# Expert weights loaded into reused memory: first weights issued when h is ready, second weights when the expert is done

### Which function is being tuned?

```python
# _moe_ref: x is (2304, 512), slot_input (8, 4, 512)
slot_input = (d.T @ x).reshape(E, S_per_e, D)
for e in range(E):
    h = np.maximum(slot_input[e] @ w1[e], 0.0)
    slot_out[e] = h @ w2[e]
x = c @ slot_out.reshape(n_slots, D)
# _moe2_ref
h = x @ w_in            # 512 x 2048
g = h - np.tanh(h)
return g @ w_out        # 2048 x 512
```

### Which lines change?

The second argument is new: the semaphore `h_full`, which counts the finished `up(e)`. The first weight of expert 5, 6 or 7 is issued once `up` of expert 0, 1 or 2 is done, the second weight once its `down` is done. The first weight of the next expert now stands ahead of the second weight of the one before. The order of the issues becomes 5 first, 6 first, 5 second, 7 first, 6 second, 7 second; it was 5 first, 5 second, 6 first, 6 second, 7 first, 7 second.

```diff
@@ experts_mlp, block.sync
-            load_weights(sp, w_used)
+            load_weights(sp, h_full, w_used)
@@ program
-        def late(sp, w_used):
-            for e in range(RING, E):
-                sp.wait_ge(w_used, e - RING + 1)
-                load(sp, e, 0)
-                load(sp, e, 1)
+        def late(sp, h_full, w_used):
+            for e in range(RING, E + 1):
+                if e < E:
+                    sp.wait_ge(h_full, e - RING + 1)
+                    load(sp, e, 0)
+                if e > RING:
+                    sp.wait_ge(w_used, e - RING)
+                    load(sp, e - 1, 1)
             sp.wait_ge(w_used, 4)
             src = dram["moe2_w_in"].rearrange("(k p) f -> p k f", p=P)
```

### Where does the old version spend its time?

The page is one execution under the profiler, slowest core; times in us unless marked ns, Lnnn a source line. Parts: engine busy times, 40 slices in busy tenths (PEclk is TensorE's granted clock), DMA queues, the critical chain, the costliest instruction groups (busy, mean ns, idle before and its releaser), DMA issues. The chain is left out here.

```text
span 854.7 us, 16519 instructions
## 1 busy us (share of the span) xinstructions
PE 796.5 (93%) x5819; PEld 601.0 (70%) x5819; DVE 522.3 (61%) x985; ACT 503.1 (59%) x856; POOL 248.6 (29%) x156
## 2 busy tenths in 40 slices
PE   4899999999999999999999998787599999999998
PEld 4677777777777777777777765443248888888886
DVE  3666766676676676677667673500066676676763
ACT  3576676666766666676666653110086766667662
POOL 2304403413412421431430300000077344343442
PEclk8999999999999999999999999899799999999999
DMA  5443303303302311320330537079930000000000
GB/s 138 157 128 84 85 2 84 83 6 76 83 22 61 83 41 42 83 56 27 83 78 6 188 137 295 2 261 397 404 120 13 13 25 25 25 25 25 25 25 25
DMA packets 82160, 75.49 MB, mean 88 GB/s; under 512 B 42448, under 2 KB 60880, under 8 KB 81616
## 3 DMA queue, kind: packets, MB, share of 16 engines
q1 hardware_dynamic: 79792, 74.47, 27.5%
q10 hardware_dynamic: 2336, 0.59, 0.3%
HBM read 70.32 MB, written 4.72 MB: 88 GB/s over the span
## 5 line engine op out<-in xcount | busy, mean ns | idle before, releaser
L535 ACT ACTIVATE prob<-ps,neg_max 128x512 f32<-128x512 f32 (+1 forms) x144 | 141.6, 984 | 146.5 <-DVE spare L442 145.3
L321 PE MATMUL ps<-ident,prob 128*128 128x128 f32 x1296 | 164.7, 279 | 11.4 <-ACT prob L535 9.4
L321 PEld LDWEIGHTS ps<-ident,prob 128*128 128x128 f32 x1296 | 141.2, 141 | 38.0 <-ACT prob L535 31.6
L337 PE MATMUL ps<-probT,v_nat 128*64 128x256 f32 (+1 forms) x1152 | 153.6, 411 | 0.0
L438 DVE TENSOR_REDUCE part_neg<-ps 128x1 f32<-128x512 f32 x160 | 109.2, 691 | 54.1 <-PE ps L276 46.6
L412 DVE COPY probT<-ps 128x128 f32<-128x128 f32 (+1 forms) x208 | 86.6, 442 | 66.9 <-PE ps L321 63.3
L211 POOL TENSOR_TENSOR kT<-k_raw,ones 128x1152 fp32r<-128x1152 f32 x15 | 31.6, 2108 | 304.9 <-ACT k_raw L507 304.9
L507 ACT ACTIVATE probT<-ps 128x512 f32<-128x512 f32 x192 | 106.3, 603 | 21.7 <-PE ps L321 21.2
L276 PE MATMUL ps<-kT,qT_hi 64*128 64x512 f32 (+1 forms) x768 | 109.5, 359 | 6.4 <-ACT k_raw L507 4.0
L337 PEld LDWEIGHTS ps<-probT,v_nat 128*64 128x64 f32 x1152 | 77.0, 136 | 51.0 <-issue 3.2
L1013 PE MATMUL ps<-w_hi,g_even 128*128 128x512 f32 x320 | 102.7, 392 | 2.2 <-POOL g_even L1097 2.0
(11 more groups left out here) (147 smaller groups left out, 1102.5 us busy)
## 6 DMA issues: line engine op xcount, KB each, us to landing
slot<-in_moe_w SPq DMA_DIRECT2D x16, 2048.0 KB, 12.8
v_nat<-in_v SPq DMA_DIRECT2D x16, 576.0 KB, 5.1
k_nat<-in_k SPq DMA_DIRECT2D x30, 288.0 KB, 4.1
q_nat<-in_q SPq DMA_DIRECT2D x32, 256.0 KB, 4.3
out<-res SPq DMA_DIRECT2D x18, 256.0 KB, 2.0
slot<-in_moe_w_in SPq DMA_DIRECT2D x2, 2048.0 KB, 20.8
slot<-in_moe_w_out SPq DMA_DIRECT2D x8, 512.0 KB, 16.8
q_nat_r<-in_q SPq DMA_DIRECT2D x32, 32.0 KB, 3.6
```

The costliest lines, as they stand in the source:

```text
L321: last = nc.tensor.transpose(dst[:, n * P:(n + 1) * P], prob[h][:, kt * P:(kt + 1) * P], ident[:])
L337: last = nc.tensor.matmul(ps[64 * h:64 * h + D, VBANK, 0:n], v_nat[par][:, h, kt, :], probT[g][:, kt, h, :], start=(kt == 0), stop=(kt == ...
L535: nc.scalar.activation(prob[h][:, 0:first], row[:, 0:first], ACT.Exp, bias=neg_max[:, j:j + 1], scale=-1.0, accum_out=sums).then_inc(exp_b ...
```

### How fast was the old version?

| what | us |
|---|---|
| median of 3 runs | 857.84 |
| profiled execution | 856.47 |
| its span | 854.7 |
| PE busy in the span | 796.5 |
| first expert matmul starts | 563.85 |
| matmuls of the first part of u start | 617.41 |
| granted TensorE clock, 616 to 622 | 0.50 |
| granted TensorE clock, 622 to 624 | 0.99 |

### What was predicted before the run?

The prediction took the expert stage to be bound by its weight transfers, ending when w_in lands. Its one term was the closed gap: 857.8 - 3.9 = 853.9 us, with a range of 852.4 to 856.2 us.

### Did it help?

The kernel needs nearly the same time, 0.46% less.

The kernel with the change takes 853.7 us (median of 20 runs, 852.49 to 858.68), and the kernel before 858.7 us in the 20 runs beside it (856.82 to 864.31). The ratio is 0.9954, with a 95% interval of 0.9941 to 0.9968. That is about 4.0 us less, counted on 858.7, with 2.7 to 5.1 us for the interval. The ratio isn't the quotient of the two medians, which are 5.0 us apart; the 4.0 us are counted from the ratio.

The account below looks back on a forecast made before the run.

Parts of the forecast that it names:

- What bounds the stage: Expert stage: weight transfers bound it; w_in lands last, soT is ready at 613.2 us, first matmul of u starts at 617.41.
- The size of the gap: Weight stream after expert 4's weights: queues empty from about 569.3 to 573.2 us; closing this saves 3.9 us.
- Whether the early issue is early enough: Expert 5's first weight: issued when h of expert 0 is full, 567.44 us, its bytes flow from about 568.8 without a gap.
- the first weights of experts 6 and 7: Weight stream: issued by 572.3 us with expert 5's second weight, these three carry the queue past 585 us.
- The new order: Expert stage: last second weight, still sixth transfer, lands near 603.5 us, soT is ready near 608, w_in still ends last.
- the prediction's own 5.3 us for a weight: Weight stream: each weight transfer was taken to last about 5.3 us.
- The sum: Whole kernel: 857.8 us before, less the 3.9 us gap, gives 853.9 us.
- The danger that was named: TensorE at u: longer w_in wait keeps clock low over sixteen more matmuls, costing about 7 us; chance of slower 0.03.

### Why was the prediction right, and where a term was missing?

The main cause of the 4.0 us is a gap in the stream of weights that the early issue of one transfer closes: from 570 to 571 us nothing moved before the change, and 254 GB/s after it. The order in which TensorE gets the weights doesn't bring the gain. Two kernels show it. With only expert 5's first weight issued at the end of the first h, and the old order kept, the kernel took 854.7 us, a ratio of 0.9958 to before (0.9942 to 0.9975); the whole change gave 0.9954 (0.9941 to 0.9968). With the new order but the stream started at the end of expert 0, it took 857.35 us, a ratio of 0.9997 (0.9983 to 1.001).

- **What bounds the stage.** The prediction said that the landing of w_in does, since soT was ready 4.2 us ahead of the first matmul that needs both. It held: after the change TensorE waits 6.24 us for w_in, and with one 2 MB transfer taken out ahead of w_in the matmul came another 4.73 us earlier, and the kernel took 847.73 us. The Trainium skill, DMA: Bandwidth & Descriptors, section Rules for kernel authors, advises to issue a DMA early and to wait on its semaphore late. The trace agrees, in a narrower form: the transfer that gained by it was w_in, which is the last two of the eight transfers, while what was issued early is the first of them.
- **The size of the gap.** It was read from the DMA share of the windows as 3.9 us, from 569.3 to 573.2. The distance from the first expert matmul to the first of u shrank from 53.56 to 49.57 us, by 3.99. That the two agree to 0.1 us is in part luck. It is one execution of each kernel, and with only expert 5's first weight issued early the same closed gap brought the matmul 2.4 us forward, in an execution whose stream ran slower for four us. The 20 runs of each give 4.0 us, with 2.7 to 5.1 for the interval. The agreement of the times is luck in part too: 853.9 was counted from 857.84 us, the median of 3 runs, and the kernel before took 858.7 us in the 20 runs beside the 853.7.
- **Whether the early issue is early enough.** The bytes were expected 1.3 us after the issue, with no gap behind expert 4's weights. The share from 568 to 570 is 1.08, and from 570 to 571 it is 0.87 at 254 GB/s: the seam between the transfers shows, but it doesn't open. One issue was read too early: the first weights of experts 6 and 7 were both to go out by 572.3 us, but expert 7's waits for the h of expert 2. It went out at 574.56 us after the change, 9.80 us after the first expert matmul, which is 573.65 on the scale of before. Three weights were issued ahead of it and carried the queue, so it cost nothing.
- **The new order.** The last second weight was expected near 603.5 us, and soT near 608. Expert 7's second product, which waited for that weight, started at 604.29 and soT was ready at 608.7, in an execution whose expert stage began 0.91 us later. The 603.5 doesn't follow from the prediction's own 5.3 us for a weight: six of them from 569.3 end at 601.1. The two places are right because the measured spacing is wider, about 5.5 us (from the seam near 570.2 to 614.33 for eight transfers, an estimate). TensorE's waits moved from first weights (7.9 us) to second ones (3.5 us), and all that this spared went into the wait for w_in.
- **The term that was missing.** The sum had only the gap, and took the rest of the path as unchanged. TensorE's clock wasn't quite: the granted clock was 0.50, which is 1.2 GHz, from 612 to 618, after an idle of 6.24 us, and the first sixteen matmuls of u took 9.68 us instead of 9.40. From the start of these matmuls the clock stayed at 0.50 for about 5.2 us, against 4.6 before (estimates from the mean clock of the windows), and half of the 0.6 us more is the 0.28 us. So 0.28 us of the 3.99 were given back. From the first expert matmul to the end of the span it is 3.71 us less.
- **The danger that was named.** The clock was to stay low over sixteen more matmuls and cost 7 us. It didn't: the granted clock was 1.00 again from 620, and the next eight matmuls took 3.60 us, as before. The Trainium skill, TensorE: Matmul & The Clock Gate, section Part 1: The HAM clock gate, says that "the default state is throttled, and activity releases the throttle". By that rule a longer wait ahead of u risks the start of u and no more, and the trace agrees. The kernel with one weight less has the other side of it: after an idle of 2.27 us the same sixteen matmuls took 8.54 us, with about 2.9 us at 0.50 (the same estimate).

What stays open: with the old order and expert 5's first weight issued early, the first matmul of u came 1.6 us later than with the whole change, counted from the first expert matmul, in one profiled execution of each. The stream moved only 273 GB/s from 576 to 580 there. Whether that belongs to the order or to that execution isn't settled; the intervals of the two ratios overlap almost wholly. A slow stretch isn't the old order's alone: the kernel with the new order and one weight less moved 318 GB/s from 571 to 577, where the kernel with the change moved 367 from 570 to 576.

### What carries over to other kernels?

Where a stage ends on the last of a row of transfers, look for the stretches in which the queues are empty, and ask which semaphore the next transfer could have gone by. Closing such a gap can move the last transfer by about the length of the gap; here 3.9 us of gap gave 3.99 us in one trace and 2.4 in another, so the rate of the stream behind the gap has to be read too. Reordering the transfers ahead of the last one only moved the engine's waits about here, as the last one was waited for anyway.

### What did the runs show of the hardware?

- At some seams between 2 MB transfers, placed by counting 5.3 to 5.5 us for each (an estimate), the rate falls: it was 254 GB/s from 570 to 571 with the change, between 397 and 369 in the us beside it, and 240 and then 186 GB/s over two us in the kernel with the old order and the early issue. From 580 to 582 the kernel with the change moved 344 and 352 GB/s. Later seams don't show: from 582 to 616 no us of it was below 379 GB/s. The windows give no reason.
- On one core the stream of the kernel with the change held 376 to 424 GB/s over whole stretches of 2 and 4 us from 576 to 612. The Trainium skill, HBM Reference, section Specifications (TRN2), states about 425 GB/s for a core that streams alone; the trace agrees for its fastest stretches, and its mean from 582 to 616 was 402 GB/s.
- The time of u's first sixteen matmuls went with the time that the granted clock stayed at 0.50, which is 1.2 GHz, after they began: 8.54, 8.80, 9.40, 9.43 and 9.68 us with about 2.9, 3.5, 4.6, 4.7 and 5.2 us at 0.50. The latter are estimates from the mean clock of windows of 2 us. The idle time ahead was 2.27, 4.04, 4.87, 6.25 and 6.24 us. That is nearly the same order, but no straight rule: the last two waits are alike and the times are 0.25 us apart.
